# First group of a chunked delta-rule chain on Trainium2: copies, on-chip rows and the order on VectorE rearranged

### What is the reference?

```python
def _attn_ref(q, k, v, beta):            # 4 batches, 8 heads, 768 tokens, head size 48
    k_n = k / (np.linalg.norm(k, axis=-1, keepdims=True) + 1e-06)
    for t in range(S):
        y[:, :, t] = einsum('bhd,bhde->bhe', q[:, :, t], state)
        v_old = einsum('bhde,bhd->bhe', state, k_n[:, :, t])
        state += beta_t * einsum('bhd,bhe->bhde', k_n[:, :, t], v[:, :, t] - v_old)
    return y

x = attn_out.reshape(B * S, H * D)       # 3072 tokens x 384
h = x @ w_in                             # 384 x 2048
x = where(h >= 1, h, where(h <= -1, 0, (h + 1) ** 2 / 4)) @ w_out
h = x @ w2_in
out = (h * clip(h + 3, 0, 6) / 6) @ w2_out
```

### Which lines change?

ScalarE copies the diagonal blocks of the first four k k' products into `KD` first, with a semaphore of their own (`kd_sb`) on which the first inversion waits, and `KO` after; the square root is first called on a constant, at the program's start. The values of group 0's steps 2 and 3 are loaded into a part of `x1` at the start (`x1_v`) and scaled there, and the rows of steps 2 and 3 are read where they already lay on chip (`x1_kq`); `state_product` of these steps no longer waits for `kc`, `output_and_state` does. On VectorE, the first portion of group 1's inversion stands ahead of group 1's sums of squares, group 0's `state` and the next steps' `state_product` stand ahead of `transposed`, and the shares of the inversion that come before each of them are smaller. Two chain loads are issued one gram load earlier.

```diff
         prod = cb("prod", [128, 264])
+        one = cb("one", [128, 2])
...
         x1_kq = x1_all[:, at_kq:at_kq + (SL - KCR) * KQ].rearrange("p (s c) -> p s c", c=KQ)
+        at_v = at_kq + (SL - KCR) * KQ
+        x1_v = x1_all[:, at_v:at_v + (SL - KCR) * PW].rearrange("p (i c) -> p i c", c=PW)
         vn2, Rs2, Us2, Yt2 = (x1_all[:, 2 * PW * i:2 * PW * (i + 1)].rearrange("p (i c) -> p i c", i=2)
...
-        con_ld, kq_ld = sem("con_ld"), sem("kq_ld")
+        con_ld, kq_ld, v_ld = sem("con_ld"), sem("kq_ld"), sem("v_ld")
+        one_set, kd_sb = sem("one_set"), sem("kd_sb")
         k_ld = sems("k_ld", 3)
...
+        def values(q):
...
+            if KCR // 2 <= q < GQ:
+                return x1_v[:, 2 * q - KCR:2 * q - KCR + 2, :]
+            return vn2 if second(q) else vn
...
         def batches(ap, q):
...
                 .then_inc(kq_ld, 16)
+            e.dma_start(x1_v, chain_in[KCR * 128:SL * 128, KQ + PW:].rearrange("(s p) c -> p s c", p=128))\
+                .then_inc(v_ld, 16)
             load_norm(1)
...
             load_gram(2 * GB + 2)
-            load_gram(2 * GB + 3)
             load_chain(2)
             load_chain(3)
+            load_gram(2 * GB + 3)
             load_gram(2 * GB + 4)
...
             def state_product(q):
-                e.wait_ge(kc_ld[q % 2], 16 * (q // 2 + 1))
+                if q >= GQ:
+                    e.wait_ge(kc_ld[q % 2], 16 * (q // 2 + 1))
                 e.wait_ge(s_sb, q - 1)
...
                 e.wait_ge(x12_sb, q + 1)
-                P = rooms(q)[0]
+                P, rows = rooms(q)[0], rows_of(q)
                 for i in range(2):
...
                         m = e.matmul(P[:, i, 2 * D * p:2 * D * (p + 1)],
-                                     kc[0:KR, 2 * (q % 2) + i, 128 * p:128 * p + 128],
+                                     rows[i][0:KR, 128 * p:128 * p + 128],
                                      Sst[0:KR, (2 * q + i) % B, 2 * D * p:2 * D * (p + 1)], start=p == 0, stop=True,
...
             def rows_of(q):
+                if KCR // 2 <= q < GQ:
+                    return [x1_kq[:, 2 * q - KCR + i, :] for i in range(2)]
                 return [kc[:, 2 * (q % 2) + i, :] for i in range(2)]
...
                 take(U)
+                if GQ // 2 <= q < GQ:
+                    e.wait_ge(kc_ld[q % 2], 16 * (q // 2 + 1))
                 us = Us2 if second(q) else Us
...
             e.wait_ge(kq_ld, 16)
-            masked(2, PR[:, 1, :], [x1_kq[:, i, :] for i in range(2)])
-            masked(3, Q, [x1_kq[:, 2 + i, :] for i in range(2)])
+            masked(2, PR[:, 1, :], rows_of(2))
+            masked(3, Q, rows_of(3))
...
-            def gram_out(n, src):
-                g = n // GB
+            def block_of(n, src):
+                u = slice(2 * NP * (n % GB), 2 * NP * (n % GB + 1))
+                return u, src[:, :].rearrange("p (u c) -> p u c", c=C)
...
+            def diagonal_out(n, src):
                 e.wait_ge(gram_mm, n + 1)
                 if n % GB == 0:
-                    e.wait_ge(nb_in, g)
-                u = slice(2 * NP * (n % GB), 2 * NP * (n % GB + 1))
-                blocks = src[:, :].rearrange("p (u c) -> p u c", c=C)
+                    e.wait_ge(nb_in, n // GB)
+                u, blocks = block_of(n, src)
                 for quad in range(4):
                     a, c = HC * quad, HC * (quad % 2)
-                    e.activation(KD[a:a + HC, u, :], blocks[a:a + HC, :, c:c + HC], ACT.Copy)
+                    m = e.activation(KD[a:a + HC, u, :], blocks[a:a + HC, :, c:c + HC], ACT.Copy)
+                return m
...
+            def rest_out(n, src):
+                u, blocks = block_of(n, src)
                 for a in (HC, C + HC):
-                    m = e.activation(KO[g % 3][a:a + HC, u, :], blocks[a:a + HC, :, 0:HC], ACT.Copy)
+                    m = e.activation(KO[n // GB % 3][a:a + HC, u, :], blocks[a:a + HC, :, 0:HC], ACT.Copy)
                 m.then_inc(gram_sb, 1)
...
+            def gram_out(n, src):
+                diagonal_out(n, src)
+                rest_out(n, src)
...
             start_banks = [ybank[0], ybank[1], ybank[2], hbank[0], hbank[1], ybank[0], ybank[1], ybank[2]]
-            gram_out(0, start_banks[0])
-            norm(0)
-            for n in range(1, GB):
-                gram_out(n, start_banks[n])
...
+            e.wait_ge(one_set, 1)
+            e.activation(one[:, 1:2], one[:, 0:1], ACT.Sqrt)
+            for n in range(GB):
+                if n == GB - 1:
+                    norm(0)
+                diagonal_out(n, start_banks[n]).then_inc(kd_sb, 1)
+            for n in range(GB):
+                rest_out(n, start_banks[n])
             masked_raw(0, Q)
...
                 if n == 0:
-                    e.wait_ge(gram_sb, GB * (g + 1))
+                    if g:
+                        e.wait_ge(gram_sb, GB * (g + 1))
+                    else:
+                        e.wait_ge(kd_sb, GB)
                     e.transpose(nb, KD[:, :, :].rearrange("p u j -> p j u")).then_inc(nb_in, 1)
...
             def state_product(q):
...
                 e.wait_ge(st_mm, q - 1)
+                v = values(q)
                 for half in range(2):
...
                     src = rooms(q)[0][a, :, 0:2 * PW].rearrange("p i (u c) -> p i u c", c=2 * D)
-                    rs, v = (Rs2, vn2) if second(q) else (Rs, vn)
+                    rs = Rs2 if second(q) else Rs
                     m = e.tensor_tensor(rs[a, :, :].rearrange("p i (u d) -> p i u d", d=D),
...
+            e.memset(one[:, 0:1], 1.0).then_inc(one_set, 1)
             then(e.memset(XH[0][:, :, :], 0.0))
...
             invert_first()
+            fill_share(1, 0.01)
             norm_half(1, 0)
...
             norm_root(1)
-            fill_share(1, 0.01)
             norm(1)
             for q in range(0, GQ, 2):
-                at0 = (0.30, 0.56)[q // 2]
+                at0 = (0.20, 0.45)[q // 2]
                 for r in (0, 1):
-                    if q:
-                        fill_share(1, 0.47 + 0.05 * r)
+                    fill_share(1, at0 + 0.02 * r)
+                    state(q + r)
+                if q + 2 < GQ:
+                    for r in (2, 3):
+                        fill_share(1, 0.19 + 0.04 * r)
                         state_product(q + r)
                 for r in (0, 1):
-                    fill_share(1, at0 + 0.05 * r)
-                    state(q + r)
-                for r in (0, 1):
-                    fill_share(1, at0 + 0.10 + 0.03 * r)
+                    fill_share(1, at0 + (0.13, 0.09)[q // 2] + 0.03 * r)
                     transposed(q + r)
...
             def scale_v(q):
...
                     e.wait_ge(n_rdy, q // GQ + 1)
-                e.wait_ge(kc_ld[q % 2], 16 * (q // 2 + 1))
+                if KCR // 2 <= q < GQ:
+                    e.wait_ge(v_ld, 16)
+                    v = values(q)
+                else:
+                    e.wait_ge(kc_ld[q % 2], 16 * (q // 2 + 1))
+                    v = kc[:, 2 * (q % 2):2 * (q % 2) + 2, KQ + PW:]
                 if q >= GQ:
                     e.wait_ge(r_sb, q - 2)
-                elif q >= 2:
-                    e.wait_ge(u_mm, q - 1)
                 elif q == 1:
...
                     .unsqueeze(3).to_broadcast([128, 2, NP, D])
-                v = kc[:, 2 * (q % 2):2 * (q % 2) + 2, KQ + PW:].rearrange("p i (u d) -> p i u d", d=D)
-                dst = vn2 if second(q) else vn
-                e.tensor_tensor(dst[:, :, :].rearrange("p i (u d) -> p i u d", d=D), v, n, ALU.mult).then_inc(vn_rdy, 1)
+                v = v.rearrange("p i (u d) -> p i u d", d=D)
+                e.tensor_tensor(values(q).rearrange("p i (u d) -> p i u d", d=D), v, n, ALU.mult).then_inc(vn_rdy, 1)
...
                 masked(q)
-            scale_v(0)
-            scale_v(1)
+            for q in range(GQ):
+                scale_v(q)
             squares(1, 1)
             zero_tb(1)
-            for q in range(2, GQ):
-                scale_v(q)
             split_w(0)
...
```

### What does the profiler show before the change?

One profiled execution on the slowest core, in us unless ns is written; L12 is line 12 of the kernel. 1 busy time (PEld: TensorE's weight loads), 2 busy tenths in 40 slices (PEclk: granted clock), 3 DMA queues, 4 the chain that ended last, 5 costly groups with the idle time before them and its releaser, 6 DMA issues. The chain is left out here.

```text
span 1125.8 us, 22319 instructions
## 1 busy us (share of the span) xinstructions
PE 1067.3 (95%) x9684; PEld 883.9 (79%) x9684; DVE 692.9 (62%) x1263; ACT 471.1 (42%) x892; POOL 121.8 (11%) x86
## 2 busy tenths in 40 slices
PE   5877788799999999999999989999999999999998
PEld 5876576678888888788888868888888888888886
DVE  6986769878776777677544447564454444445443
ACT  6143455445545555444344457542333323233322
POOL 2411342120000000000000025220000000000000
PEclk8887899899999999999999999999999999999999
DMA  7032746575556555565555458400000000000000
GB/s 286 1 115 80 252 132 215 172 224 163 168 169 197 156 159 161 156 183 161 149 158 172 127 171 288 145 28 1 29 1 29 1 1 29 1 29 1 29 1 28
DMA packets 43360, 128.50 MB, mean 114 GB/s; under 512 B 5248, under 2 KB 5376, under 8 KB 43264
## 3 DMA queue, kind: packets, MB, share of 16 engines
q1 hardware_dynamic: 43264, 127.09, 36.0%
HBM read 109.77 MB, written 17.30 MB: 113 GB/s over the span
## 5 line engine op out<-in xcount | busy, mean ns | idle before, releaser
L1291 DVE SCALAR_TENSOR_TENSOR gf<-ua,ub 128x512 f32<-128x512 f32 x96 | 66.5, 693 | 196.0 <-ACT ub L1252 196.0
L511 PE MATMUL ybank<-ghi,wpair 128*128 128x512 f32 x240 | 102.9, 429 | 7.7 <-DVE ghi L964 6.2
L496 PE MATMUL HB<-xhi,wpair 128*128 128x512 f32 x240 | 98.7, 411 | 2.0 <-DVE xlo L954 1.9
L961 DVE TENSOR_TENSOR gf<-ua,HB 128x512 f32<-128x512 f32 x80 | 54.6, 683 | 74.2 <-ACT ua L703 73.4
L512 PE MATMUL ybank<-ghi,wpair 128*128 128x512 f32 x240 | 96.2, 401 | 0.0
L497 PE MATMUL HB<-xlo,wpair 128*128 128x512 f32 x240 | 94.6, 394 | 0.0
L498 PE MATMUL HB<-xhi,wpair 128*128 128x512 f32 x240 | 94.4, 393 | 0.0
L701 ACT ACTIVATE ua<-HB 128x512 f32<-128x512 f32 x80 | 47.7, 596 | 110.7 <-PE HB L498 110.4
L1296 DVE TENSOR_TENSOR glo<-gf,ghi 128x512 fp32r<-128x512 f32 x112 | 90.0, 804 | 3.9
L1251 ACT ACTIVATE ua<-HB 128x512 f32<-128x512 f32 x48 | 28.7, 598 | 141.4 <-PE HB L1203 141.4
L1216 PE MATMUL ybank<-ghi,w2hi 128*128 128x512 f32 x216 | 84.1, 389 | 0.0
(11 more groups left out here) (192 smaller groups left out, 2386.2 us busy)
## 6 DMA issues: line engine op xcount, KB each, us to landing
wpair<-wsplit SPq DMA_DIRECT2D x160, 384.0 KB, 3.2
kc<-chain_in SPq DMA_DIRECT2D x24, 896.0 KB, 5.9
wraw<-w_mlp SPq DMA_DIRECT2D x32, 384.0 KB, 4.6
wsplit<-wpair SPq DMA_DIRECT2D x16, 768.0 KB, 5.1
kblk<-k_block SPq DMA_DIRECT2D x6, 768.0 KB, 6.5
out_t<-x SPq DMA_DIRECT2D x6, 768.0 KB, 3.3
kg<-gram_in SPq DMA_DIRECT2D x16, 256.0 KB, 3.1
x<-gram_in SPq DMA_DIRECT2D x2, 768.0 KB, 6.3
```

What stands on the lines that cost most here:

```text
L496: e.matmul(hbank[F % 2][:, :], wh[:, 0, c], xhi[x][:, k, :], start=k == 0, stop=False)
L511: e.matmul(ybank[k][:, :], wh[:, 1, c], ghi[F % 2][:, :], start=f == 0, stop=False)
L1291: e.scalar_tensor_tensor(gi[:, :], ua[i][:, :], 6.0, ub[i][:, :], ALU.min, ALU.mult)\
```

### What were the times without the change?

| what | before |
|---|---|
| time, median of 3 | 1128.72 us |
| the profiled execution, its time | 1127.66 us |
| its span in the profile | 1125.8 us |
| TensorE busy | 1067.3 us (95%) |
| VectorE busy | 692.9 us (62%) |
| ScalarE busy | 471.1 us (42%) |
| GpSimd busy | 121.8 us (11%) |
| mean granted TensorE clock | 0.976 of full speed |

### What did the forecast say?

TensorE was taken as the bound from the first MLP unit on; 17 to 19 us won before it less 2 to 4 lost in the first gates gave about 15 to 16, so 1113 us, between 1106 and 1121.

### Did it help?

Run time went down by 0.6%.

| what | before | after |
|---|---|---|
| time, median of 4 runs each | 1128.83 us | 1122.97 us |
| ratio, 95% interval | | 0.994 (0.992 to 0.9961) |
| the profiled execution, its time | 1127.66 us | 1123.47 us |
| its span in the profile | 1125.8 us | 1121.7 us |
| TensorE busy | 1067.3 us | 1062.9 us |

A forecast was written before the change was run, and what follows sets the result against it.

The forecast's parts named there:

- TensorE is the bound from the first unit on, so only the earlier start counts: From the MLP's first unit, at 112.0 us before, TensorE bounds and is untouched; the gain is how much earlier that starts.
- The put-off steps cost 2 to 4 us: In the first gates, about 12 postponed inversion steps of some 0.4 us were to take 2 to 4 us back.
- Step 0 starts 2.5 us earlier: At the start, diagonals copied first let the first inversion begin some 4.7 us earlier, taking 2.5 us off up to step 0.
- The update of step 2 starts at 79 to 80 us, once VectorE subtracts earlier: In steps 0 to 3, this update, at 93.6 us before, was to start 13 to 14 us earlier, 2.5 included.
- Smaller portions ahead of the last states and copies give back 3 to 5 us more, so the first unit starts at 93 to 95: Before the MLP, smaller inversion portions on VectorE were to win 3 to 5 us more, starting it near 93 to 95.
- Rows without a DMA wait, and VectorE's new order, bring 10.5 to 11.5 us of it at the update: In steps 0 to 3, no DMA wait plus states and subtractions first: 13 to 14 us with the start's 2.5 included.

### Why was the prediction wrong in size?

The direction was right and the size was not: 15 to 16 us were forecast, 5.9 were measured. **The main cause of the measured outcome:** the change won 10.1 us up to the first MLP unit (it starts at 101.9 us and not at 112.0) and lost 5.4 of them in the ten units behind it, which end at the first product of group 1's corrected block. There, inversion steps of group 1 that the change put off now stand inside the first gates, between the maximum and the cast (`ghi`) that TensorE waits for; the first gate's wait grew from 0.6 to 4.3 us. That is shown: with the put-off steps done in the 5.8 us in which VectorE sat idle ahead of the first gate, and nothing else changed, that wait was 0.4 us, group 1's block started at 133.6 us in place of 140.0, and the kernel took 0.9903 of the time before in place of 0.994, about 4 us less.

The forecast missed on both sides: 17 to 19 us were to be won up to the first unit and 10.1 were, and 2 to 4 were to be lost behind it and 5.4 were. (By its own terms, 13 to 14 and 3 to 5, the gain was 16 to 19 and the sum 12 to 17.) Step by step:

- *TensorE is the bound from the first unit on, so only the earlier start counts.* True only from group 1's block on, where seven of the eight kernels need 981 to 984 us to the end. Between the first unit and the block VectorE decides too: 32.8 us before, 38.2 after.
- *The put-off steps cost 2 to 4 us.* Right mechanism, too small: 5.4 us. About 12 steps of 0.4 us were counted, which is 4.8 us, and no reason was given for taking less. VectorE did 16 of these steps in the stretch in place of 5. One, in the first gate, took 1.85 us, since GpSimd split a weight tile at that moment; with those splits cut to 16 of 384 columns the same step took 0.36 us, the first gate's wait was 2.8 us, and the stretch took 32.2 us in place of 38.2. Before the change two steps in the stretch were as long (1.88 and 1.83 us), but they stood behind their gate's cast. In all, TensorE waited 11.4 us for `ghi` and `glo` in the stretch in place of 7.0, and was busy 26.8 us in place of 25.5, at a granted clock of 0.87 in place of 0.90.
- *Step 0 starts 2.5 us earlier.* It was 1.2 us (64.5 for 65.7). The diagonals first are worth 3.9 us there: with all copies first again, ScalarE's corrected block started at 66.2 us and not 62.3. Against it stand two further scalings on GpSimd in the middle of the first inversion (the square root that ScalarE takes first came 1.5 us earlier without them) and the transposition of 1.9 us set ahead of the sums of squares, which the forecast had named.
- *The update of step 2 starts at 79 to 80 us, once VectorE subtracts earlier.* It started at 83.3, so 10.3 us earlier in place of 13 to 14. VectorE's subtraction was done at 78.9 us, about where the forecast needed it. What it left out is TensorE's own order: TensorE was busy without a break from 73.4 to 83.3 us, at the end with the transposed results of steps 0 and 1 and 2.05 us of filler products, before it came to the update. Of the lateness ahead of that, 1.3 us is step 0 and another part a gap of 2.0 us in TensorE's products at 68.3 us, where the profile names no wait; it was 0.5 us before the change, and between 0.6 and 2.3 us in four of the experiments. The cause of the gap stays open. Nor had VectorE's work alone held the subtraction before the change: it sat idle for 4.9 us ahead of its first transposed copy, which came behind TensorE's products of state and rows; those had waited 3.7 us for their rows and then ran at about half the full clock (3.33 and 3.62 us, 1.92 and 1.95 after).
- *Smaller portions ahead of the last states and copies give back 3 to 5 us more, so the first unit starts at 93 to 95.* This step failed most. From the update of step 2 to the first unit it was 18.4 us before and 18.6 after. With the smaller shares the steps in front of the last transposed copy were longer ones, and two of them took 1.86 and 1.52 us beside GpSimd's work, and TensorE waited 3.7 us for that copy. With VectorE's old order and shares put back the same stretch took 16.1 us, with GpSimd's splits cut 14.4.
- *Rows without a DMA wait, and VectorE's new order, bring 10.5 to 11.5 us of it at the update.* With only the start left (diagonals first, earlier chain loads), rows by DMA and the old order, the first unit already started at 105.0 us, 7.0 of the 10.1 us, and the time was 0.9942 of before, the same as with everything. Much of the DMA wait was gone there already: 0.25 and 1.3 us in place of 3.7, with the loads issued 3.4 us earlier; what the earlier loads are worth by themselves was not measured. Kept rows with the old order gave 102.0 us at the first unit and 0.9914 in the time. On top of the start, the kept rows alone gave 2.2 us at the update and 3.0 at the first unit, the new order alone nothing and 1.4, both together 4.9 and 3.1.

### What carries over to other kernels?

Work that is put off has to be followed to where it lands: an order that brings the first product forward can lose its gain if the postponed steps then stand between two halves of a gate, while the same engine idles just ahead of it. When one engine's result comes earlier, look at what the engine that takes it still has to do in its own order, filler included. When two parts of a change shorten the same wait, count the wait once, and price a step not by its usual length but by what the other engines do at the place it is moved to.

### What did the runs show of the hardware?

GpSimd and VectorE held each other up, and which of them lost turned within one stretch (GpSimd's spans are rough in this profile). In the first inversion after the change a GpSimd multiplication took 12.15 us (the same one took 2.16 us before) while VectorE's short steps ran on, pairs of them in 0.44 to 0.49 us; then GpSimd did its next four operations in 5.03 us and pairs of VectorE's steps took 2.56 us. The kernel before shows the like: two of GpSimd's masking operations took 12.30 us there beside the inversion, and two others 2.51. GpSimd's timeline after, and VectorE's lines in the same time:

```profile
24.09 12.15 POOL L1115 TENSOR_TENSOR ksq<-kblk 128x768 f32<-128x768 f32 x1 [19.83 <-DMA bet<-beta_block]
...
34.31 0.44 DVE L898 TENSOR_TENSOR prod<-Nb,Tb 128x92 f32<-128x92 f32 x2
...
36.20 5.03 POOL L1098 TENSOR_TENSOR x<-x,mask 128x512 f32<-128x512 f32 x4
36.30 2.56 DVE L898 TENSOR_TENSOR prod<-Nb,Tb 128x96 f32<-128x96 f32 x2
```

The granted clock fell after TensorE had idled. Before the change it idled 3.7 us for rows at 74.6 to 78.3 us, at a clock of 1.00 till then, and from 81 to 93.5 us it was granted 0.54 of full speed, near the lower level of 1.2 GHz; after the change, TensorE ran without idle time from 74 to 83.5 us and was granted 1.00. Sixteen passes of the second product of state and rows took 3.62 us before and 1.95 after, and of the first 3.33 and 1.92, so the change won 3.1 us there beside the wait itself. In the first gate it was the other way round: from 117 to 125 us before the change TensorE had waited 0.6 us twice and was granted 1.00; after the change it waited 4.3 us ahead of 111.9 and was granted 0.79 from 107 to 115 us and 0.84 from 115 to 125.
